# A second layer by seven products of halves: one batch's 8 group products become 14 half passes, and a first convolution tap moves to ScalarE

## The chip, the cores and the metric

One core of a Trainium2 chip runs the whole program. The metric is device time in microseconds (us); the profile gives one further execution of the same kernel.

## The reference

Two batches of 768 rows pass through three blocks in turn.

```python
x = banded_attention(q, k, v)             # 8 heads of 64 -> x: (2, 768, 512)
# block 2: feed-forward with a convolution and a gate
h = relu(x @ w_in)                        # (2, 768, 1024)
c = sum(conv_w[k] * shift(h, k - 1) for k in range(3))   # three taps along the rows
x2 = (h * sigmoid(c)) @ w_out             # (2, 768, 512)   <- the layer that changes
# block 3: spatial gating
h = relu(x2 @ w_in2); u, v = halves(h)    # 512 columns each
v = (v - mean) / sqrt(var + 1e-6)
out = (u * (w_spatial @ v + b)) @ w_out2  # (2, 768, 512)
```

All of it is float32. The products after attention are made of three products each: every operand is split into a rounded part ("hi", made by a cast on ScalarE) and its rest ("lo", a subtraction on VectorE), and TensorE adds hi x hi, hi x lo and lo x hi.

## The kernel before, in words

Every engine has its instructions written out in one fixed order; semaphores join the engines. TensorE's order after attention is: `second_layer(0)`, six `value_half` and eight `gate_half` of batch 0, `second_layer(1)`, six `value_half` and eight `gate_half` of batch 1, and then the spatial products (`mix`, `second_mix`) and `result`. A further branch (`general`) for masks that are not a narrow band is in the program and does not run here.

**Second layer before.** Features lie on the partitions, so 1024 features are KF = 8 tiles, the 512 outputs are KD = 4 tiles, and the 768 rows are two column parts c = 0 and c = 1 of 382 and 386 columns (SPLIT = 382). One group is one output tile of one part: 8 feature tiles x 3 matmuls in one PSUM bank. Eight groups make 192 matmuls per batch. `banks[n % 4]` holds group n, so group 4 takes the bank of group 0 and waits until `rest_of_x2(0)` has read it (L1790 and L1791). ScalarE's `round_x2` (L891) copies a bank to the hi part and VectorE's `rest_of_x2` (L1269) makes the lo part out of the bank and that copy.

**What feeds it.** For each feature tile and part, VectorE computes three taps (`taps`, L1245 and twice L1248), ScalarE a sigmoid (L879), VectorE the product with h (`gate`, L1255), ScalarE the hi part (`round_g`, L884), VectorE the lo part (`rest_of_g`, L1261). Gate number i runs over (batch, part, tile): 16 to 23 are batch 1, part 0, and 24 to 31 are part 1. The taps of batch 1, part 1 (`taps(3, m)`) stand on VectorE after the first four `rest_of_x2` of batch 0. The gates of batch 1 stand in a loop of sixteen steps s, mixed with the normalisation of batch 0's values: `row_stats` (L1274, L1276), `normalise_v` (L1281), `rest_of_v` (L1287). In that loop the statistics of value tiles 3, 4 and 5 stand at s = 9, 10, 11, in front of gates 25, 26, 27. ScalarE has its own copy of the loop: at s = 8 it does `relu_u(2)` (L909, the third gate half's bank) and then `relu_v(3)` (L898), which `row_stats(3)` waits for.

**The spatial product of batch 1** is already made by seven products of halves (`second_mix`). Its sums are made on GpSimd and it is not changed.

**Weights** come in 512 KB chunks through two staging buffers (`load_chunk`, L605); ScalarE rounds (`split_hi`, L845) and VectorE takes the rest (`split_lo`, L1340).

Of the kernel before, what the change touches and what calls it, by code (L numbers as in the profile page):

```python
# [4 lines left out]
F32 = mybir.dt.float32  # L5
# [83 lines left out]

SH = NT // 2  # L90
# [19 lines left out]
def build_program(nc, q, k0, k1, v0, v1, n_keys, weights, conv_w, b_spatial, out):  # L110
    ctx = ExitStack()
    with ctx:
# [11 lines left out]
        region("small", 3072)  # L124
# [43 lines left out]
        spare = small("spare", [P, 1])  # L168
        zeros = small("zeros", [P, 512], mybir.dt.bfloat16)
        assert small.used <= 3072  # L170
# [22 lines left out]
        c_width = (SPLIT, S - SPLIT)  # L193
        c_sb = [[put(f"c_sb{b}{c}", [P, KF, c_width[c]], F32, *c_home[b][c]) for c in range(2)] for b in range(B)]
        g_hi = [[put(f"g_hi{b}{c}", [P, KF, c_width[c]], F32R, *c_home[b][c]) for c in range(2)] for b in range(B)]
# [8 lines left out]
        vr = [put("vr0", [P, VR, DM], F32, "c1", KF * (S - SPLIT) * 4), put("vr1", [P, NT, DM], F32, "late")]  # L204
# [177 lines left out]
        b_in = {name: sem(f"{name}_in") for name in ("b11", "b12", "b21", "b22")}  # L382
# [119 lines left out]
        def gate_place(i):  # L502
            part, m = divmod(i, KF)
            b, c = divmod(part, 2)
            return b, c, m, half_cols(c)

        def half_cols(c):
            return (slice(0, SPLIT), slice(SPLIT, S))[c]
# [12 lines left out]

        def tap_no(kappa, m):
            return TAPS * (KF * kappa + m)
# [75 lines left out]
        def _(sp):  # L599
# [58 lines left out]
            for n in range(NW1 + 2, CHUNKS):  # L658
                if n == AFTER_WI + 2:
                    sp.wait_ge(x2_done, 2 * KD * B)  # L660
                    sp.dma_start(bsp[:], b_spatial.partition_broadcast(P)).then_inc(bsp_in, 16)
# [3 lines left out]
            for name, first, n in (("b12", 2, 3), ("b11", 0, 1), ("b22", 3, 2), ("b21", 1, 4)):  # L665
                chunk, at_col = divmod(first * SH * C, WCH)
                split = WCH - at_col
                sp.dma_start(t_raw_sb[n][:, 0:split], weights[AFTER_WI + chunk, :, at_col:WCH]).then_inc(b_in[name], 16)
                sp.dma_start(t_raw_sb[n][:, split:SH * C], weights[AFTER_WI + chunk + 1, :, 0:SH * C - split]
                             ).then_inc(b_in[name], 16)  # L670
# [9 lines left out]
        def _(pool):  # L680
# [82 lines left out]

            for i in range(B * NT):
# [13 lines left out]
            pool.wait_ge(b_in["b12"], 32)  # L778
            pool.wait_ge(b_in["b11"], 32)
            nc.gpsimd.tensor_tensor(t_raw_sb[1][:], t_raw_sb[3][:], t_raw_sb[1][:], ALU.subtract).then_inc(t_raw, 1)  # L780
            pool.wait_ge(t_raw, 1)
            pool.wait_ge(b_in["b22"], 32)
# [4 lines left out]
            pool.wait_ge(b_in["b21"], 32)  # L787
# [49 lines left out]
        def _(act):  # L837
# [38 lines left out]
            def sigmoid(i):  # L876
                b, c, m, _ = gate_place(i)
                act.wait_ge(tapped, tap_no(2 * b + c, m) + TAPS)
# [6 lines left out]

            def round_x2(i):
                n = i % (2 * KD)
                c, m = divmod(n, KD)
                cols = half_cols(c)
# [1214 lines left out]
```

## Time and profile before

| | |
|---|---|
| Median of 3 runs | 357.75 us (357.56 to 357.88) |
| The profiled execution's own time | 357.44 us |
| Its span (first to last instruction) | 355.6 us |
| Busy: TensorE / VectorE / ScalarE / GpSimd | 349.9 / 238.1 / 184.5 / 119.9 us |
| Granted TensorE clock | 1.000 |

Busy times are sums of an engine's instructions with overlaps counted once. The time outside the span, 357.44 - 355.6 = 1.84 us, is start and end of the program. In a timeline the start times matter as much as the durations: instructions of one engine are pipelined, so the distance from one start to the next, and not the duration, is what one more instruction costs.

### The profile page before, as it was taken

What the parts mean: (1) busy time and instruction counts of PE and PEld (TensorE: products, weight loads), DVE (VectorE), ACT (ScalarE), POOL (GpSimd) and SP (SyncE); (2) the same over time, 40 slices, a digit from 0 to 9 for tenths busy, and PEclk for the clock granted to TensorE, in tenths of its full rate; (3) what the DMA queues carried; (4) which work ended last, traced back from release to release, by engine and by line L of the source; (5) the groups of instructions that cost most, each with busy time, mean ns of one, the idle gap of its engine ahead of it and who ended that gap; (6) DMA issues with size and microseconds to landing.
All of it is one profiled execution on the core that took longest, in us unless ns stands there. A gap on an engine that the chain in (4) does not pass through costs nothing.

```text
span 355.6 us, 7412 instructions
## 1 busy us (share of the span) xinstructions
PE 349.9 (98%) x2872; PEld 319.0 (90%) x2873; DVE 238.1 (67%) x580; ACT 184.5 (52%) x459; POOL 119.9 (34%) x181
## 2 busy tenths in 40 slices
PE   8999999999999999999999999999999999999996
PEld 4558898999889999999889999998899999998885
DVE  6996898878876698689785860213965899964000
ACT  4987777777766688653374731113565017213212
POOL 4888897445554000000020300001465660224000
PEclk9999999999999999999999999999999999999999
DMA  7962342433314033213000000001154500001222
GB/s 225 394 242 68 111 130 75 127 117 114 113 47 164 2 118 121 78 42 118 0 2 0 1 2 0 2 0 45 65 173 124 203 0 2 0 0 65 107 101 93
DMA packets 13384, 30.12 MB, mean 85 GB/s; under 512 B 1696, under 2 KB 4768, under 8 KB 13344
## 3 DMA queue, kind: packets, MB, share of 16 engines
q1 hardware_dynamic: 13056, 29.46, 24.6%
q8 instruction: 24, 0.39, 0.4%
q10 hardware_dynamic: 288, 0.13, 0.2%
q14 instruction: 16, 0.13, 0.1%
HBM read 26.44 MB, written 3.15 MB: 83 GB/s over the span
## 4 chain that ended last, share of the span: by engine, by line
PE 88%; DVE 5%; POOL 5%; issue 1%; ACT 1%; DVEq 0%; ACTq 0%; POOLq 0%
PE bank L1775 19%; PE bank L1777 19%; PE bank L1776 19%; PE bank L1731 16%; PE bank L1710 4%; PE bank L1686 4%; PE bank L1640 3%; PE bank L1864 3%; POOL p_sb L720 2%; DVE p_sb L1211 2%; POOL w_lo L737 1%; DVE denom L1220 1%; PE bank L1742 1%; DVE c_sb L1248 1%; POOL w_hi L732 1%
## 5 line engine op out<-in xcount | busy, mean ns | idle before, releaser
L1731 PE MATMUL bank<-xT,w_hi 128*128 128x384 f32 x256 | 69.6, 345 | 0.0
L720 POOL TENSOR_SCALAR p_sb<-p_sb,denom 128x256 f32<-128x256 f32 (+1 forms) x96 | 47.8, 511 | 35.8 <-DVE denom L1222 35.8
L851 ACT ACTIVATE p_sb<-p_sb,row_min 128x256 f32<-128x256 f32 (+1 forms) x96 | 46.3, 487 | 14.8 <-DVE row_min L1211 14.8
L741 POOL TENSOR_SCALAR rstd<-mean_var 128x1 f32<-128x1 f32 x12 | 4.7, 389 | 128.8 <-DVE mean_var L1276 128.8
L1731 PEld LDWEIGHTS bank<-xT,w_hi 128*128 128x128 f32 x256 | 45.7, 188 | 0.6 <-issue 0.3
L1731 PE MATMUL bank<-xT,w_lo 128*128 128x384 f32 x128 | 44.1, 344 | 0.0
L1248 DVE SCALAR_TENSOR_TENSOR c_sb<-h_sb,conv_sb,c_sb 128x382 f32<-128x382 f32 (+1 forms) x64 | 42.3, 661 | 2.3
L1775 PE MATMUL bank<-g_hi,w_hi 128*128 128x386 f32 (+1 forms) x128 | 43.3, 338 | 0.0
L1777 PE MATMUL bank<-g_hi,w_lo 128*128 128x386 f32 (+1 forms) x128 | 43.2, 337 | 0.0
L1776 PE MATMUL bank<-g_lo,w_hi 128*128 128x386 f32 (+1 forms) x128 | 43.1, 336 | 0.0
L1211 DVE CUSTOM_DVE_ANT_0 p_sb<-bank,table 128x256 f32<-128x256 f32 (+1 forms) x96 | 33.0, 398 | 4.9 <-PE bank L1640 4.9
L1686 PE MATMUL bank<-ident,p_sb 128*128 128x128 f32 x176 | 29.0, 281 | 0.4 <-POOL p_sb L720 0.2
L859 ACT COPY pt_sb<-bank 128x512 f32<-128x512 f32 (+1 forms) x44 | 23.9, 543 | 8.4 <-PE bank L1686 8.0
L891 ACT ACTIVATE x<-bank 128x382 fp32r<-128x382 f32 (+1 forms) x16 | 7.9, 493 | 38.4 <-PE bank L1777 38.2
L916 ACT CAST gt_hi<-gt_raw 128x384 fp32r<-128x384 f32 x16 | 8.2, 513 | 35.8 <-DVE gt_raw L1299 19.1
L1686 PEld LDWEIGHTS bank<-ident,p_sb 128*128 128x128 f32 x176 | 20.3, 140 | 7.0 <-POOL p_sb L720 4.4
L1269 DVE TENSOR_TENSOR x<-bank,x 128x382 fp32r<-128x382 f32 (+1 forms) x16 | 8.7, 556 | 26.2 <-ACT x L891 26.2
L1776 PEld LDWEIGHTS bank<-g_lo,w_hi 128*128 128x128 f32 x128 | 24.2, 189 | 0.0
L1777 PEld LDWEIGHTS bank<-g_hi,w_lo 128*128 128x128 f32 x128 | 24.1, 189 | 0.0
L1731 PEld LDWEIGHTS bank<-xT,w_lo 128*128 128x128 f32 x128 | 24.1, 188 | 0.0
L1775 PEld LDWEIGHTS bank<-g_hi,w_hi 128*128 128x128 f32 x128 | 24.1, 188 | 0.0
L1710 PE MATMUL bank<-pt_sb,v_sb 128*64 128x128 f32 x352 | 23.2, 278 | 0.3 <-DVE pt_sb L1228 0.3
(141 smaller groups left out, 845.4 us busy)
## 6 DMA issues: line engine op xcount, KB each, us to landing
stage<-in_weights SPq DMA_DIRECT2D x17, 512.0 KB, 3.3
v_sb<-in_v SPq DMA_DIRECT2D x8, 390.0 KB, 3.8
k_sb<-in_k SPq DMA_DIRECT2D x8, 384.0 KB, 4.0
out_dram<-out_sb SPq DMA_DIRECT2D x11, 256.0 KB, 2.0
q_sb<-in_q SPq DMA_DIRECT2D x13, 192.0 KB, 2.4
v_sb<-in_v SPq DMA_DIRECT2D x6, 260.0 KB, 4.0
k_sb<-in_k SPq DMA_DIRECT2D x5, 256.0 KB, 3.6
stage_late<-in_weights SPq DMA_DIRECT2D x2, 512.0 KB, 10.5
```

Of the source, the lines that this page charges most:

```text
L720: nc.gpsimd.tensor_scalar(probs_h, probs_h, denom[:, u % SLOTS, h:h + 1], 1.0, ALU.mult, ALU.mult).then_inc(scaled, 1)
L851: nc.scalar.activation(p_sb[:, u % SLOTS, h, 0:n], p_sb[:, u % SLOTS, h, 0:n], ACT.Exp, bias=row_min[:, u % SLOTS, h:h + 1], scale=-1.0, a ...
L859: nc.scalar.copy(pt_sb[:, u % PT_SLOTS, :, 0:n], pt_ps(u)[:, :, 0:n]).then_inc(pt_in, 1)
L1211: nc.vector.tensor_tensor_reduce(out=p_sb[:, u % SLOTS, h, 0:n], in0=score_cols(u, h), in1=table[:, at_col:at_col + n], scale=slope(2 * hp ...
L1248: nc.vector.scalar_tensor_tensor(dst, src, w, dst, ALU.mult, ALU.add).then_inc(tapped, 1)
L1640: return nc.tensor.matmul(score_cols(u, h)[part * PART:(part + 1) * PART, near], queries[rows, at_query:at_query + PART], keys_t[rows, at_ ...
L1686: last = nc.tensor.transpose(pt_ps(u)[:, h, c:c + P], p_sb[:, u % SLOTS, h, c:c + P], ident[:])
L1710: last = nc.tensor.matmul(xt_ps[h * D:(h + 1) * D, tt * P:(tt + 1) * P], rows[:, h * DV:h * DV + D], pt_sb[:, u % PT_SLOTS, h, n * P:(n + ...
L1731: last = nc.tensor.matmul(h_bank(j)[:, 0:C], w, x, start=r == 0, stop=r == F1_GROUP - 1)
L1775: nc.tensor.matmul(ps, a_hi, b_hi, start=start, stop=False)
L1776: nc.tensor.matmul(ps, a_hi, b_lo, start=False, stop=False)
L1777: return nc.tensor.matmul(ps, a_lo, b_hi, start=False, stop=stop)
```

## The change

Batch 1's second layer is computed as a 2 x 2 block product with seven block products instead of eight. A is the weight (halves of the output tiles by halves of the features), B the gated activations (halves of the features by two column parts of now 384 columns each). A block product is two passes i = 0, 1 of 4 feature tiles x 3 matmuls. Sums of weight blocks S1 to S4 and of activation blocks T1 to T4 are made and split into hi and lo first, and the block results are put together from PSUM banks and copies.

What is added, moved and removed, by engine:

- **TensorE**: 14 passes of 12 matmuls in place of 8 groups of 24, in the order A11B11, A12B21, S4B22, S2T2, A22T4, S3T3, S1T1.
- **VectorE, the loop of sixteen steps**: gates 16 to 18 and the last `rest_of_x2` of batch 0 stand ahead of it; the sixteen `rest_of_g` of batch 1 leave it, with four `rest_of_g11` in it at s = 9 to 12. The sums S1, S3, S2, S4 stand in it at s = 3, 5, 7, 8, `rest_of_f2_s(4)` at s = 11 and `(2)` at s = 13, sums T1 at s = 9 to 12 and T3 at s = 13 to 15 and behind it.
- **VectorE, behind the loop**, from when batch 0's last gate half is done: four `rest_of_g21`, four T2 sums, four `rest_of_g22`, four T4 sums, `rest_of_f2_t(2)`, the sum c11, the other rests of T and S, and the sums and rests of the results.
- **VectorE, taps**: `taps(3, m)` has two instructions in place of three. **ScalarE** makes the first tap (`take_first_tap`, eight instructions, each with a per-partition scale), and they stand right behind `round_g(15)` and ahead of `round_x2(0)` of batch 0.
- **ScalarE**: `round_f2_s(4)` at s = 10 and `(2)` at s = 12; `round_g` 24 to 27 are left out; then the casts of T, S and the results, and copies of four pairs of banks.
- **GpSimd**: the two columns that part 0 gained get their three taps in ten small instructions of 128 x 8.
- **Sync's queue**: four loads of 512 KB (the weight blocks again) after batch 0's second layer; the loads of chunks 12 and 13 now wait for the last result sum of the layer.

```diff
+F2_PASSES = tuple((what, i) for what in ("A11B11", "A12B21", "S4B22", "S2T2", "A22T4", "S3T3", "S1T1") for i in range(MH))
...
+                if n == AFTER_WI:
+                    sp.wait_ge(x2_done, 2 * KD)
+                    for name, a, f, place_of in (("22", 1, 1, 1), ("21", 1, 0, 3), ("11", 0, 0, 2), ("12", 0, 1, 4)):
+                        sp.dma_start(f2_s_raw_sb[place_of][:],
+                                     weights[NW1 + MH * a:NW1 + MH * a + MH, :, f * FH * P:(f + 1) * FH * P
+                                             ].rearrange("m p n -> p m n")).then_inc(again_in[name], 16)
+
+                    sp.wait_ge(f2_summed, len(F2_SUMS))
...
+            for m in range(KF):
+                take_first_tap(m)
             for n in range(2 * KD):
                 round_x2(n)
...
+            for s in range(TG):
+                gate(2 * KF + s)
+            rest_of_x2(2 * KD - 1)
             for s in range(2 * KF):
                 if s < VR:
                     row_stats(s)
                 if NT + VR <= s < NT + 2 * VR:
                     row_stats(s - NT)
-                gate(2 * KF + s)
+                if s >= TG:
+                    gate(2 * KF + s)
...
-                if s >= 1:
-                    rest_of_g(2 * KF + s - 1)
+                if KF < s <= KF + FH:
+                    rest_of_g11(s - KF - 1)
+                    sum_f2_t(1, s - KF - 1)
+                if KF + FH < s:
+                    sum_f2_t(3, s - KF - FH - 1)
                 if 2 <= s < 2 + VR:
                     rest_of_v(s - 2)
+                if s in (3, 5, 7, 8):
+                    sum_f2_s(F2_S_SUMS[(3, 5, 7, 8).index(s)])
+                if s in (11, 13):
+                    rest_of_f2_s((4, 2)[s // 2 - 5])
...
+            sum_f2_t(3, FH - 1)
+
+            dve.wait_ge(u_done, 2 * KH)
+            for f in range(FH):
+                rest_of_g21(f)
+            for f in range(FH):
+                sum_f2_t(2, f)
+            for f in range(FH):
+                dve.wait_ge(f2_t_raw, f2_t_sum_no(3, f))
+                dve.wait_ge(f2_t_raw, f2_t_sum_no(2, f))
+                rest_of_g22(f)
+            for f in range(FH):
+                sum_f2_t(4, f)
+            dve.wait_ge(f2_t_raw, f2_t_sum_no(4, FH - 1))
+            rest_of_f2_t(2)
+            for i in range(MH):
+                sum_f2("c11", i)
+            rest_of_f2_t(4)
+            rest_of_f2_t(3)
+            rest_of_f2_s(3)
+            rest_of_f2_t(1)
+            for i in range(MH):
+                sum_f2("xr", i)
+            rest_of_f2_s(1)
...
+            def second_layer_by_halves():
+                pe.wait_ge(left_v, NT)
+                pe.wait_ge(g_lo_in, g_rest_no("g11", FH - 1))
+                for i in range(MH):
+                    f2_pass("X", i, w2_block(0, 0), lambda f: (g_hi[1][0][:, f, :], g11_lo[:, f, :]))
+                pe.wait_ge(g_lo_in, g_rest_no("g21", FH - 1))
+                for i in range(MH):
+                    f2_pass("Y", i, w2_block(0, 1), lambda f: (g_hi[1][0][:, FH + f, :], g21_lo[:, f, :]))
+                pe.wait_ge(left_u, 2 * KH)
+                pe.wait_ge(f2_s_lo_in, F2_S_SPLITS.index(4) + 1)
+                pe.wait_ge(g_lo_in, g_rest_no("g22", FH - 1))
+                for i in range(MH):
+                    f2_pass("R", i, w2_sum(4), lambda f: (g_hi[1][1][:, FH + f, :], g_lo_sb(FH + f, 1)))
+                pe.wait_ge(f2_s_lo_in, F2_S_SPLITS.index(2) + 1)
+                pe.wait_ge(f2_t_lo_in, f2_t_split_no(2, FH - 1))
+                for i in range(MH):
+                    pe.wait_ge(f2_summed, f2_sum_no("c11", i))
+                    f2_pass("X", i, w2_sum(2), f2_t(2), adding=True)
...
```

## Rows read from the trace of the kernel before

**Rows 1.** The page's busy time, share and instructions of each engine.

```profile
PE 349.9 (98%) x2872; PEld 319.0 (90%) x2873; DVE 238.1 (67%) x580; ACT 184.5 (52%) x459; POOL 119.9 (34%) x181
```

**Rows 2.** Waits of TensorE, whole span: total us, times, longest us.

```profile
PE bank L1742 <- POOL zeros L681: 1.3, 1, 1.3
...
```

**Rows 3.** Stages: us, busy PE, PEld, DVE, ACT, POOL; PEclk, DMA share, GB/s.

```profile
138.64:155.38 16.74, 16.74 (x98) 16.74 (x97) 12.34 (x23) 11.01 (x22) 0.00 (x0) 1.00 0.30 94
...
188.76:205.42 16.66, 16.66 (x97) 16.66 (x96) 10.78 (x25) 9.60 (x21) 3.43 (x6) 1.00 0.01 1
205.42:239.10 33.68, 33.68 (x193) 33.68 (x193) 8.85 (x17) 6.31 (x13) 0.00 (x0) 1.00 0.00 0
```

**Rows 4.** TensorE's timeline where group 4 of batch 0 begins.

```profile
155.38 0.34 PE L1775 MATMUL bank<-g_hi,w_hi 128*128 128x386 f32 x1
```

**Rows 5.** ScalarE's timeline at the same place: `round_g(15)`, then four `round_x2`.

```profile
152.76 0.52 ACT L884 CAST g_hi<-h_sb 128x386 fp32r<-128x386 f32 x1 [0.42 <-DVE h_sb L1255]
154.08 2.05 ACT L891 ACTIVATE x<-bank 128x382 fp32r<-128x382 f32 x4 [0.80 <-PE bank L1777]
```

**Rows 6.** VectorE's timeline there: `rest_of_x2`, taps of one tile, a weight rest.

```profile
154.60 2.12 DVE L1269 TENSOR_TENSOR x<-bank,x 128x382 fp32r<-128x382 f32 x4 [0.73 <-ACT x L891]
156.63 0.42 DVE L1245 TENSOR_SCALAR c_sb<-h_sb,conv_sb 128x386 f32<-128x386 f32 x1
157.08 1.28 DVE L1248 SCALAR_TENSOR_TENSOR c_sb<-h_sb,conv_sb,c_sb 128x386 f32<-128x386 f32 x2
158.28 1.22 DVE L1340 TENSOR_TENSOR wi_lo<-stage,wi_hi 128x1024 fp32r<-128x1024 f32 x1
```

**Rows 7.** ScalarE's timeline: exponentials with a per-partition operand, 128 and 256 wide; sigmoids.

```profile
59.66 0.40 ACT L851 ACTIVATE p_sb<-p_sb,row_min 128x128 f32<-128x128 f32 x1 [0.66 <-DVE row_min L1211]
...
61.91 0.51 ACT L851 ACTIVATE p_sb<-p_sb,row_min 128x256 f32<-128x256 f32 x1
62.31 0.20 ACT L851 ACTIVATION_READ_ACCUMULATOR p_sb<-p_sb,row_min 128x1 f32 x1
...
173.05 1.75 ACT L879 ACTIVATE c_sb<-c_sb 128x382 f32<-128x382 f32 x4
```

**Rows 8.** ScalarE's timeline: `relu_v(3)`, at s = 8 of its loop.

```profile
195.94 0.59 ACT L898 ACTIVATE vr<-bank 128x512 f32<-128x512 f32 x1
```

**Rows 9.** VectorE's timeline from `row_stats(3)`, s = 9, to the loop's end.

```profile
197.44 0.69 DVE L1274 BATCH_NORM_STATS2 stats<-vr 128x6 f32<-128x512 f32 x1
...
200.14 0.53 DVE L1255 TENSOR_TENSOR h_sb<-c_sb,h_sb 128x386 f32<-128x386 f32 x1
200.59 0.54 DVE L1281 TENSOR_SCALAR vr<-vr,mean_var,rstd 128x512 f32<-128x512 f32 x1
201.04 0.55 DVE L1261 TENSOR_TENSOR g_lo<-h_sb,g_hi 128x386 fp32r<-128x386 f32 x1
201.51 0.69 DVE L1274 BATCH_NORM_STATS2 stats<-vr 128x6 f32<-128x512 f32 x1
...
202.40 0.53 DVE L1255 TENSOR_TENSOR h_sb<-c_sb,h_sb 128x386 f32<-128x386 f32 x1
...
203.78 0.68 DVE L1287 TENSOR_TENSOR vn<-vr,vn 128x512 fp32r<-128x512 f32 x1
204.38 0.55 DVE L1255 TENSOR_TENSOR h_sb<-c_sb,h_sb 128x386 f32<-128x386 f32 x1
...
209.34 1.22 DVE L1261 TENSOR_TENSOR g_lo<-h_sb,g_hi 128x386 fp32r<-128x386 f32 x2
```

**Rows 10.** VectorE's timeline: a sum, and a second that reads the first's output.

```profile
306.39 0.55 DVE L1325 TENSOR_TENSOR t_a<-bank,bsp 128x384 f32<-128x384 f32 x1
307.04 0.56 DVE L1333 TENSOR_TENSOR gt_raw<-bank,t_a 128x384 f32<-128x384 f32 x1
```

**Rows 11.** GpSimd's timeline: a small two-input instruction beside VectorE's at 201.04.

```profile
200.80 0.73 POOL L744 TENSOR_TENSOR rstd<-rstd,minus_half 128x1 f32<-128x1 f32 x1
```

**Rows 12.** The page's DMA issues: KB each, median us to landing.

```profile
stage<-in_weights SPq DMA_DIRECT2D x17, 512.0 KB, 3.3
```

More of the change, by code:

```diff
@@ L81 @@
 HR = 4
+FH = KF // 2
+MH = KD // 2
+F2_PASSES = tuple((what, i) for what in ("A11B11", "A12B21", "S4B22", "S2T2", "A22T4", "S3T3", "S1T1") for i in range(MH))
+F2_COPIES = tuple((what, i) for what in "yrvx" for i in range(MH))
+F2_SUMS = tuple((what, i) for what in ("c11", "xr", "c21", "c22", "c12") for i in range(MH))
+F2_BLOCKS = tuple((what, i) for what in ("c11", "c21", "c22", "c12") for i in range(MH))
+F2_S_SUMS, F2_S_SPLITS = (1, 3, 2, 4), (4, 2, 3, 1)
+F2_T_SUMS, F2_T_SPLITS = (1, 3, 2, 4), (2, 4, 3, 1)
+EDGE_STEPS = 2 * TAPS + 4
+AGAIN_A, AGAIN_B = 16, 16 + 32
 SH = NT // 2
@@ L998, in _ @@
                     relu_v(s - NT - 2 + VR)
-                if s >= 1:
+                if s >= 1 and not KF <= s - 1 < KF + FH:
                     round_g(2 * KF + s - 1)
+                if s in (10, 12):
+                    round_f2_s((4, 2)[s // 2 - 5])
                 if 2 <= s < 2 + VR:
@@ new lines, in sum_f2_s @@
+            def sum_f2_s(n):
+                s1, s2, s3, s4 = (f2_s_raw_sb[i][:] for i in range(1, 5))
+                wait_if(dve, f2_s_raw, F2_S_SUMS.index(n))
+                if n == 1:
+                    dve.wait_ge(again_in["22"], AGAIN_A)
+                    dve.wait_ge(again_in["21"], AGAIN_A)
+                    last = nc.vector.tensor_tensor(s1, s3, s1, ALU.add)
+                elif n == 3:
+                    dve.wait_ge(again_in["11"], AGAIN_A)
+                    last = nc.vector.tensor_tensor(s3, s2, s3, ALU.subtract)
+                elif n == 2:
+                    last = nc.vector.tensor_tensor(s2, s1, s2, ALU.subtract)
+                else:
+                    dve.wait_ge(again_in["12"], AGAIN_A)
+                    last = nc.vector.tensor_tensor(s4, s4, s2, ALU.subtract)
+                last.then_inc(f2_s_raw, 1)
@@ L1272, in row_stats, with rest_of_f2 @@
+            def rest_of_f2(what, i):
+                a, c = int(what[1]) - 1, int(what[2]) - 1
+                raw = f2_copy["y"][i][:] if what == "c11" else xq_raw[a, c][:, 1, i, :]
+                dve.wait_ge(x2_hi_in, 2 * KD + F2_BLOCKS.index((what, i)) + 1)
+                nc.vector.tensor_tensor(xq[a, c][:, 1, i, :], raw, xq[a, c][:, 0, i, :].bitcast(F32), ALU.subtract
+                                        ).then_inc(x2_lo_in, 1)
             def row_stats(i):
@@ L1808, in second_layer, with f2_pass, multiply @@
                     x2_parts(b, n, range(KF))
+            def f2_pass(bank, i, lhs, rhs, adding=False):
+                def multiply(w, moving, start, stop):
+                    if adding:
+                        return nc.tensor.matmul(f2_bank(bank, i), w, moving, start=False, stop=False,
+                                                skip_group_check=True)
+                    return nc.tensor.matmul(f2_bank(bank, i), w, moving, start=start, stop=stop)
+                for f in range(FH):
+                    (w_hi, w_lo), (moving_hi, moving_lo) = lhs(i, f), rhs(f)
+                    multiply(w_hi, moving_hi, f == 0, False)
+                    multiply(w_hi, moving_lo, False, False)
+                    last = multiply(w_lo, moving_hi, False, f == FH - 1)
+                last.then_inc(x2_done, 1)
```

312 lines of the change are left out of this document (266 added, 46 removed).

## The prediction

> **What bounds the kernel now.** I read the page's busy table first: TensorE is busy 98% of the span and nobody else over 67% [rows 1]. Then the chain that ended last, which is TensorE for 88% of the span, and the waits of TensorE: its longest in the whole execution is 1.3 us at the start [rows 2]. Then the stages. From the start of batch 0's second layer at 138.64 to the end of batch 1's at 239.10 TensorE has no gap at all; batch 1's layer takes 33.68 us for 192 matmuls, 0.1754 us each, and the 96 gate matmuls, which are 384 wide as the new ones will be, take 16.66 us, 0.1735 each [rows 3]. So a matmul saved there is 0.175 us saved, and equally any wait put in front of TensorE there is paid in full, because nothing behind it has slack to give back. The question is whether VectorE and ScalarE, which have room on average, have it at the moments that count. For that I read their timelines at two seams: around 155 us, and from 196 us to the start of batch 1's layer at 205.42.
>
> **The gain on TensorE.** 14 x 12 = 168 matmuls for 192. At 0.174 (between the two rows above, nearer to the 384-wide one) the layer takes 29.2 us unstalled, against 33.68: -4.5 us. At 0.1754 it would be -4.2.
>
> **First seam: the eight first taps on ScalarE.** Group 4 of batch 0 begins at 155.38 without a gap [rows 4]. It needs bank 0 free, that is `rest_of_x2(0)`, which began at 154.60 [rows 6], 0.52 after `round_x2(0)` at 154.08 [rows 5]. ScalarE has little room ahead of that: `round_g(15)` begins at 152.76 and frees the engine for the next instruction 0.41 later, at 153.17 (0.41 is the distance of the sigmoids: 1.75 us for four, less 0.52 for the last, over three [rows 7]). Now eight taps stand there.
> What one costs: no such instruction is in the trace. From below, a sigmoid 382 wide, 0.41 apart. From above, the exponential, which also has a per-partition operand from SBUF: 0.40 us at 128 wide and 0.51 at 256, so 0.62 at 384; the next instruction behind the 256-wide one starts 0.40 after it, which with the same 0.11 for the width gives 0.51 apart [rows 7]. I take 0.51, because the tap has that operand and the sigmoid has not.
> Then `round_x2(0)` begins at 153.17 + 8 x 0.51 = 157.25, VectorE's rest at 157.77 and, 0.56 later plus 0.04 for the signal, TensorE at 158.37: a stall of 3.0 us in place of none. With 0.41 it is 2.2.
> The Trainium skill, ScalarE: Activation LUTs, section What ACT_TABLE_LOAD costs, states that a pointer operand adds about 93 ns to an ACTIVATE; eight would be 0.74 us on top of the sigmoid's price, 2.9 instead of 2.2 us of stall, and the exponential's rows agree with it.
> The two instructions left of a tile's taps still save VectorE 8 x 0.45 (156.63 to 157.08 [rows 6]) = 3.6 us, but it then waits no less for TensorE's value tiles, so this covers the 3.0 us by which it starts late and gives nothing more.
> The edge columns on GpSimd are ten small instructions begun at about 139; VectorE's instruction at 201.04 ran in its usual 0.55 beside a 0.73 us one of GpSimd's [rows 9, 11]. I price them at nothing; if each held VectorE for 0.1 us, ScalarE's `round_g(15)` would be 1.0 us later and the stall 1.0 us longer. They are done some 10 us before the first sigmoid of batch 1, which now waits for them too, and ScalarE's new wait for the weight splits is met at about 164. The later seams move with the first.
>
> **Second seam: VectorE before A12B21.** `row_stats(3)` waits for `relu_v(3)`, which ScalarE does behind the third gate half, so it is timed by TensorE: 195.94 + 0.59 [rows 8], plus 0.04. VectorE is idle before it also in the new order: the four S sums cost 4.6 us and the eight `rest_of_g` that leave give 3.8. So VectorE's chain starts at 196.57 + 3.0 = 199.6. The four loads for S start when the layer of batch 0 ends at 172.4 + 3.0; four times 3.3 us [rows 12] is 188.6 even one after the other, in front of S4 at about 195.
> From `row_stats(3)` on, VectorE before was solid: 197.44 to 210.56 [rows 9], made of three statistics (0.89), seven gates (0.45 to 0.47), three normalisations (0.45), eight rests of g (0.47) and three of v (0.60), in all 12.9 us. None of it is removed up to the fourth `rest_of_g21`; there are eight rests of g again (four g11, four g21). Added are eight sums T1 and T3 (8 x 0.47 = 3.8) and two rests of S (2 x 1.14 = 2.3; 1.22 us long [rows 6], less the 0.08 by which such instructions overlap). T1 reads what g11 must be done with: the spacing of a dependent pair is 0.65 and not 0.47 [rows 10], I take 0.15 more for each of four, 0.6. Sum: 12.9 + 3.8 + 2.3 + 0.6 = 19.6 us, to 219.2.
> TensorE meanwhile: it finishes batch 0's gates at 205.42 + 3.0 = 208.4. A11B11 needs the fourth g11. Up to there VectorE has three statistics 2.7, four gates 1.8, three normalisations 1.4, four g11 at 0.62, three T1 1.4, one rest of S 1.1 and one of v 0.6: 11.5 us, to 211.1. Stall 2.7. The two passes take 4.2, to 215.3; g21 is there at 219.2. Stall 3.9.
> So the layer begins 2.7 us late and loses 3.9 in it.
>
> **Behind A12B21.** With X = 219.2 TensorE has 12 passes of 2.09 = 25.1 us. VectorE behind X: four T2, four g22, four T4, 0.15 to wait, four rests, the sum c11 = 16 x 0.47 + 0.15 + 0.56 = 8.2; TensorE wants it after 4 passes, 8.4. Then c11, eight rests of T4 and T3, S3 and T1's four, and the sum xr: to 16.1, wanted at 16.7. ScalarE's casts (0.41 each) end before these. The last results of columns 0 to 383 are read while S1T1's two passes run, and of the others under three value tiles. All covered, but the first by 0.2 us: I count nothing and keep 0.3 for the range. Sync loads chunk 12 about 1.6 us into the value phase, 3.3 us to land, before ScalarE's split at about 6; nothing.
>
> **Sum.** The layer ends at 219.2 + 25.1 = 244.3 instead of 239.10: +5.2. In terms: +3.0 + 2.7 + 3.9 - 4.5 = +5.1. Everything behind runs as before. Against the profiled execution 357.44 + 5.15 = 362.6; the median lies 0.3 above it: 362.9.
>
> **Rivals.**
> The other side (faster): VectorE and ScalarE keep up, only TensorE's count matters: 357.75 - 4.5 = 353.3. For it: both are below 70% busy [rows 1]. Against it: the two orders above. It decides where all stalls together are under 4.5 us; the g21 one alone is already 215.95 - (205.42 + 4.2) = 6.3 us with no tap stall at all (chain from 196.57, two stalls together). It would need VectorE's added 6.7 us to be 4.6 us less. Chance 0.04; no measurable change 0.02.
> The taps cost nothing (the bank's wait is somehow met): then only VectorE's chain, X = 196.57 + 19.6 = 216.2, end at 241.3, +2.2: 359.9. For it: ScalarE is 52% busy; against: [rows 4, 5]. Chance 0.11; between it and the forecast lies the stall of 2.2 us (362.1).
> The granted clock falls. Before it is 1.00 in every stage [rows 3], but the longest gap was 1.3 us [rows 2], and I forecast three of 2.7 to 3.9. If the clock falls to the lower level (1.2 of 2.4 GHz) for about one pass of 12 matmuls after one stall, that is +2.1 us, 365.0; twice, 367. Chance 0.18.
> The Trainium skill, TensorE: Matmul & The Clock Gate, section Why this matters for your kernels, warns that idle gaps between bursts of matmuls bring the clock back to half; by it the 3.9 us stall is at risk and the time would be the 365.0 of this rival. No row of this trace shows a gap so long.
> My forecast as it stands: 0.65.
>
> **Numbers.** 362.9. The ends: 359.7 (taps hidden, 359.9, with a little room) and 365.2 (one fall of the clock, or edge columns 1.0, the tight wait 0.3 and dependent pairs at 0.18 more together). The likeliest case alone: 362.0 (tap spacing 0.41, matmul 0.1735) to 364.2. Chances: faster by over 0.2% (0.7 us, about what a measurement of this kernel tells from no change) 0.04, within 0.02, slower 0.94.
>
> **What the profile after would show.** First seam: TensorE idle about 3.0 us at 155.4, released by VectorE's `rest_of_x2(0)`, with eight ScalarE copies 0.51 apart in front. Then all stages up to the gate halves as long as before. VectorE solid from about 199.6 to past 219. Two waits of TensorE on `g_lo`, before the first and before the third pass, 2.7 and 3.9 us. After that 12 passes in 25.1 us with no wait over 0.3. From 244 to the end as before. I am wrong if VectorE is idle in that stretch, if TensorE's stalls before A12B21 add up to less than 8, or if the clock row is below 1.00.

## The result, and the profile after

The changed kernel takes 363.51 us (median of 4 runs, 362.73 to 365.95), the kernel before beside it 357.65 (4 runs, 357.09 to 357.88): a ratio of 1.0178, 95% interval 1.0126 to 1.0229, 1.8% slower. The forecast was 362.9, the range 359.7 to 365.2. Six more runs on another occasion gave 365.41 (362.86 to 367.07), so this kernel scatters by more than 1%; the one before scatters by 0.2% beside it, and by 0.4% over all its runs (356.73 to 358.32). The reason is told below. The execution profiled after the change took 364.04 us, its span is 362.2, so 1.84 us lie outside it, as before.

The page's busy time of each engine after the change; it answers to [rows 1]. TensorE has 24 matmuls fewer and is busy 1.5 us less, though its share falls to 96%; VectorE has gained 24.6 us and ScalarE 16.1.

```profile
PE 348.4 (96%) x2848; PEld 317.0 (88%) x2849; DVE 262.7 (73%) x618; ACT 200.6 (55%) x491; POOL 122.4 (34%) x191
```

The waits of TensorE after the change (total us, times, longest us), which answer to [rows 2]. Three new ones stand ahead of the 1.3 us wait at the start, all released by VectorE: the one before group 4 of batch 0 (the tap stall), and those in front of A11B11 and A12B21 (the second and the third stall).

```profile
PE bank L2095 <- DVE x L1451: 2.8, 1, 2.8
PE bank L2134 <- DVE g_lo L1457: 2.5, 1, 2.5
PE bank L2134 <- DVE g_lo L1462: 2.1, 1, 2.1
PE bank L2062 <- POOL zeros L782: 1.3, 1, 1.3
```

TensorE's timeline at the three places and at the end of the layer. The first answers to [rows 4]. What to read is the distance of the starts.

```profile
154.95 0.34 PE L2097 MATMUL bank<-g_hi,w_lo 128*128 128x382 f32 x1
158.12 0.69 PE L2095 MATMUL bank<-g_hi,w_hi 128*128 128x386 f32 x1 [2.83 <-DVE x L1451]
158.60 0.53 PE L2096 MATMUL bank<-g_lo,w_hi 128*128 128x386 f32 x1
158.93 0.52 PE L2097 MATMUL bank<-g_hi,w_lo 128*128 128x386 f32 x1
...
161.41 0.34 PE L2096 MATMUL bank<-g_lo,w_hi 128*128 128x386 f32 x1
...
209.52 0.34 PE L2097 MATMUL bank<-x,wi_lo 128*128 128x384 f32 x1
212.34 0.54 PE L2134 MATMUL bank<-g_hi,w_hi 128*128 128x384 f32 x1 [2.48 <-DVE g_lo L1457]
...
218.00 0.34 PE L2134 MATMUL bank<-g_hi,w_lo 128*128 128x384 f32 x1
220.41 0.44 PE L2134 MATMUL bank<-g_hi,w_hi 128*128 128x384 f32 x1 [2.07 <-DVE g_lo L1462]
...
245.73 0.39 PE L2095 MATMUL bank<-wi_hi,xq 128*128 128x512 f32 x1
```

Without a wait the next matmul starts 0.17 us behind the last one. So group 4 was due at 155.12 and began at 158.12 (3.00 us late), A11B11 at 209.69 and 212.34 (2.65), A12B21 at 218.17 and 220.41 (2.24). Behind the first stall matmuls start 0.32 apart instead of 0.17, until 161.41: the granted clock is down to half, which is the lower of its two levels (1.2 of 2.4 GHz). Such a stretch is called a fall below. The stages of TensorE after the change, in the columns of [rows 3] (PEclk is the seventh value), show the same:

```profile
158.12:161.41 3.29, 3.29 (x11) 3.29 (x12) 3.25 (x6) 1.81 (x4) 0.00 (x0) 0.52 0.02 5
205.00:209.60 4.60, 4.60 (x28) 4.53 (x27) 4.29 (x9) 3.35 (x6) 1.55 (x3) 1.00 0.00 0
212.34:218.17 5.83, 5.83 (x24) 5.68 (x24) 5.83 (x11) 1.58 (x4) 0.00 (x0) 0.71 0.02 4
220.41:245.73 25.32, 25.32 (x145) 25.32 (x145) 20.91 (x41) 14.72 (x31) 0.00 (x0) 1.00 0.00 1
```

The ten matmuls begun from 158.12 to 161.41 would take 1.75 us at 0.175 each; they took 3.29, so the first fall costs about 1.53 us. The same comes out when it is counted to 209.69: from group 4 to the layer it is 51.57 us, against 50.04 from 155.38 to 205.42 before [rows 3, 4]. The two passes at 212.34 take 5.83 us. The same 24 matmuls take 4.16 where the clock stays up (the combined version below), so this fall costs about 1.66.

With these, the end of the layer is added up from the trace: it lies at 245.73, and before at 239.10 [rows 3]. TensorE reaches batch 0's second layer 0.26 earlier (138.38 for 138.64): -0.26; tap stall +3.00; first fall +1.53; second stall +2.65; second fall +1.66; third stall +2.24; and 33.68 us of matmuls replaced by 4.16 + 25.32 = 29.48: -4.2. Sum +6.62, measured +6.63. The run is 6.60 us longer, so nothing is gained or lost behind the layer.

ScalarE's timeline at the first seam and at `relu_v(3)`, which answer to [rows 5] and [rows 8]:

```profile
152.52 0.52 ACT L1003 CAST g_hi<-h_sb 128x386 fp32r<-128x386 f32 x1 [0.42 <-DVE h_sb L1437]
152.94 4.16 ACT L1006 ACTIVATE c_sb<-h_sb,conv_sb 128x384 f32<-128x384 f32 x8
157.00 0.47 ACT L1037 ACTIVATE x<-bank 128x382 fp32r<-128x382 f32 x1
...
199.94 0.59 ACT L1044 ACTIVATE vr<-bank 128x512 f32<-128x512 f32 x1
```

The eight first taps run from 152.94 to the `round_x2(0)` at 157.00: 4.06 us, 0.51 each, with the freed bank behind them in the same queue. VectorE's timeline, its `rest_of_x2(0)`, `row_stats(3)` and what ends the second and third stall ([rows 6, 9]):

```profile
157.50 0.56 DVE L1451 TENSOR_TENSOR x<-bank,x 128x382 fp32r<-128x382 f32 x1 [3.88 <-ACT x L1037]
...
200.56 0.69 DVE L1549 BATCH_NORM_STATS2 stats<-vr 128x6 f32<-128x512 f32 x1 [3.78 <-ACT vr L1044]
...
211.64 0.55 DVE L1457 TENSOR_TENSOR g_lo<-h_sb,g_hi 128x384 fp32r<-128x384 f32 x1
212.30 0.56 DVE L1485 TENSOR_TENSOR h_sb<-h_sb 128x384 f32<-128x384 f32 x1
...
218.40 1.95 DVE L1462 TENSOR_TENSOR g_lo<-h_sb,g_hi 128x384 fp32r<-128x384 f32 x4
```

At 157.50 VectorE had been idle for 3.88 us, and at 200.56 for 3.78: it is 73% busy on average and has nothing to do in both places, since what could be done stands behind what it waits for. From 200.56 on it is solid, and `g_lo` is done at 212.2 and 220.35. The chain from `row_stats(3)` to the fourth `rest_of_g21` takes 19.8 us.

### The profile page after: what moved, and what is told of

Same layout as the page of the kernel before. It is cut to its first block and busy times, and to the rows that moved or that the text cites. A ratio compares the mean times of both kernels' runs of the same rounds, so it can differ in the third digit from the quotient of the medians.

```text
span 362.2 us, 7513 instructions
## 1 busy us (share of the span) xinstructions
PE 348.4 (96%) x2848; PEld 317.0 (88%) x2849; DVE 262.7 (73%) x618; ACT 200.6 (55%) x491; POOL 122.4 (34%) x191
## 5 line engine op out<-in xcount | busy, mean ns | idle before, releaser
L1428 DVE SCALAR_TENSOR_TENSOR c_sb<-h_sb,conv_sb,c_sb 128x382 f32<-128x382 f32 (+2 forms) x56 | 37.3, 666 | 2.0
L2095 PE MATMUL bank<-g_hi,w_hi 128*128 128x382 f32 (+1 forms) x64 | 22.4, 350 | 2.8 <-DVE x L1451 2.8
L2030 PEld LDWEIGHTS bank<-pt_sb,v_sb 128*64 128x64 f32 x352 | 18.8, 136 | 4.6 <-issue 3.5
L2097 PE MATMUL bank<-g_hi,w_lo 128*128 128x382 f32 (+1 forms) x64 | 22.2, 347 | 0.0
L2096 PE MATMUL bank<-g_lo,w_hi 128*128 128x382 f32 (+1 forms) x64 | 22.1, 346 | 0.0
L990 ACT ACTIVATE h_sb<-bank 128x384 f32<-128x384 f32 x32 | 15.5, 485 | 10.1 <-PE bank L2051 10.0
L1003 ACT CAST g_hi<-h_sb 128x384 fp32r<-128x384 f32 (+2 forms) x28 | 14.3, 510 | 12.1 <-DVE h_sb L1437 12.0
L1615 DVE TENSOR_TENSOR w_lo<-stage,w_hi 128x1024 fp32r<-128x1024 f32 (+1 forms) x11 | 16.2, 1471 | 5.8 <-ACT w_hi L962 5.8
L2097 PE MATMUL bank<-w_hi,vn 128*128 128x384 f32 x60 | 20.2, 336 | 0.0
```

The lines of the kernel that those rows point to most:

```text
L1428: nc.vector.scalar_tensor_tensor(dst, src, w, dst, ALU.mult, ALU.add).then_inc(tapped, 1)
L2030: last = nc.tensor.matmul(xt_ps[h * D:(h + 1) * D, tt * P:(tt + 1) * P], rows[:, h * DV:h * DV + D], pt_sb[:, u % PT_SLOTS, h, n * P:(n + ...
L2095: nc.tensor.matmul(ps, a_hi, b_hi, start=start, stop=False)
L2096: nc.tensor.matmul(ps, a_hi, b_lo, start=False, stop=False)
L2097: return nc.tensor.matmul(ps, a_lo, b_hi, start=False, stop=stop)
```

## The experiments

The kernel before was run beside each group of kernels: 357.61 us (13 runs) beside the first four, 358.01 (7 runs) beside the next four, and 357.8 (17 runs) beside the last two. Ratios are to that kernel, with their 95% intervals.

**The taps alone moved back.** All three taps of batch 1, part 1 are on VectorE again, everything else as in the change.

```
-            for m in range(KF):
-                take_first_tap(m)
             for n in range(2 * KD):
                 round_x2(n)
...
-                    if kappa == 3 and i < 2:
-                        if i == 1:
-                            dve.wait_ge(first_tap, m + 1)
-                            nc.vector.scalar_tensor_tensor(dst, src, w, dst, ALU.mult, ALU.add).then_inc(tapped, 1)
-                    elif i == 0:
+                    if i == 0:
                         nc.vector.tensor_scalar(dst, src, w, None, ALU.mult).then_inc(tapped, 1)
...
```

> The changed kernel with the taps of batch 1's second part made on VectorE again, three instructions a tile, and no first tap on ScalarE. Theory (three seams): the 2.9 us stall of TensorE before group 4 of batch 0 goes, because ScalarE's first copy of the x2 banks is no longer behind eight taps; the clock cannot fall there; the two stalls at batch 1's layer stay at about 2.6 and 3.9 us (or 2.2 after a fall of the clock in between). Time about 359.8 us: 362.8 - 3.0. Rival (VectorE is the bound throughout, the taps moved to ScalarE help it): VectorE's 3.6 us of work comes back and the time stays at 362.8 or rises.

360.25 us (359.89 to 360.4), ratio 1.0071 (1.0054 to 1.0088). The tap stall is gone and the other two stay, as the waits of TensorE in this version show:

```profile
PE bank L2128 <- DVE g_lo L1451: 2.5, 1, 2.5
PE bank L2128 <- DVE g_lo L1456: 2.1, 1, 2.1
```

What follows: the tap stall is worth about 3 us of the 5.9 by which the changed kernel is longer. The rest is what the other two stalls cost beyond the 4.2 us that the fewer matmuls bring. 360.25 is close to the 359.9 that the prediction's second rival gave to a kernel whose taps cost nothing. The mean clock is 0.995 in all four runs; in the profiled one the fall lies behind the second stall, where the third covers it.

**The taps on ScalarE, but behind the bank copies.** The eight taps stand behind the fourth `round_x2` in groups of two, two and four.

```
-            for m in range(KF):
-                take_first_tap(m)
             for n in range(2 * KD):
                 round_x2(n)
+                if n == KD - 1:
+                    take_first_tap(0)
+                    take_first_tap(1)
                 if n >= KD - 1:
                     sigmoid(2 * KF + n - KD + 1)
+                if n == KD:
+                    for m in range(4, KF):
+                        take_first_tap(m)
                 if n in (KD - 1, KD):
                     split_hi(NW2 + n - KD + 3)
+                if n == KD - 1:
+                    take_first_tap(2)
+                    take_first_tap(3)
```

> The changed kernel with the eight first taps still on ScalarE but behind the first four copies of the x2 banks instead of ahead of them. Theory: the place and not the work is what costs; no stall before group 4, time equal to that of the kernel with the taps back on VectorE within 0.5 us, about 359.8 us. Rival (ScalarE is short of time there whatever the order): VectorE's taps wait for ScalarE, x2 comes late for the third value tile, and a stall of 1 us or more shows there; time above 361.

360.9 us (360.19 to 361.38), ratio 1.0081 (1.0064 to 1.0099). The first seam has no wait. So it is the place and not the work: the same eight instructions, moved behind four copies, bring no stall there. The last two stalls are left, and in the profiled execution it is the third that the fall follows, where nothing covers it: its span is 359.6 us, that of the version above 358.1. The waits of TensorE, the stretches behind the second (PEclk 1.00) and behind the third (0.60), and the first matmuls of A11B11 and A12B21:

```profile
PE bank L2141 <- DVE g_lo L1469: 3.6, 1, 3.6
PE bank L2141 <- DVE g_lo L1464: 2.5, 1, 2.5
```

```profile
208.00:212.00 4.00, 3.87 (x22) 3.90 (x23) 3.91 (x7) 0.68 (x2) 0.00 (x0) 1.00 0.03 6
216.00:220.00 4.00, 3.80 (x13) 3.80 (x14) 4.00 (x10) 1.87 (x4) 0.00 (x0) 0.60 0.00 0
```

```profile
208.13 0.42 PE L2141 MATMUL bank<-g_hi,w_hi 128*128 128x384 f32 x1 [2.48 <-DVE g_lo L1464]
...
216.20 0.44 PE L2141 MATMUL bank<-g_hi,w_hi 128*128 128x384 f32 x1 [3.63 <-DVE g_lo L1469]
```

The two starts are 8.07 us apart, and so they are in the changed kernel (212.34 and 220.41), where the clock fell in between. So a fall behind the second stall costs nothing: the third wait is shorter by what it takes. The medians of this version and the one above differ by 0.65 us; an uncovered fall in some of the runs would make that, but only one run of each has a profile.

**Only VectorE's order changed.** The taps stay where the change put them. In the loop of sixteen steps five gates of batch 1, in place of three, stand ahead of the loop, so that no gate is queued behind the statistics of value tiles 3 to 5; g11 and T1 stand at s = 5 to 8, T3 at s = 9 to 12. No instruction is added or removed.

```
-            for s in range(TG):
+            for s in range(GATES_AHEAD):
                 gate(2 * KF + s)
...
-                if s >= TG:
-                    gate(2 * KF + s)
+                if GATES_AHEAD + s < 2 * KF:
+                    gate(2 * KF + GATES_AHEAD + s)
...
-                if KF < s <= KF + FH:
-                    rest_of_g11(s - KF - 1)
-                    sum_f2_t(1, s - KF - 1)
-                if KF + FH < s:
-                    sum_f2_t(3, s - KF - FH - 1)
+                if 5 <= s < 5 + FH:
+                    rest_of_g11(s - 5)
+                if NT + VR <= s < NT + VR + FH:
+                    sum_f2_t(3, s - NT - VR)
...
+                if 5 <= s < 5 + FH:
+                    sum_f2_t(1, s - 5)
...
-            sum_f2_t(3, FH - 1)
```

> The changed kernel with VectorE's loop reordered and nothing else: five gates in place of three ahead of the loop, all gates of batch 1 two steps and more earlier, g11 and T1 at steps 5 to 8, T3 at steps 9 to 12. The same instructions. Theory: VectorE has 3.8 us idle in front of the statistics of value tile 3 and some 4 us before, and work that waits for nothing was queued behind those statistics; moved ahead it removes the stall before the layer (2.6 us) and most or all of that before the third pass (3.9 us). The tap stall of 2.9 us stays, with its chance of a fall of the clock (1.4 us). Time 356.5 to 358.5 us. Rival (the sheer amount of added VectorE work sets it): the stalls only move to the second-layer passes behind, time above 361.

358.44 us (10 runs, 356.63 to 359.91), ratio 1.0014 (0.9997 to 1.0032): no change that can be told from the kernel before, and 5.1 us less than the changed kernel's 363.51. Of its waits the tap stall stays, that before A11B11 is gone and that before A12B21 shrinks to 0.2:

```profile
PE bank L2096 <- DVE x L1452: 2.8, 1, 2.8
...
PE bank L2135 <- DVE g_lo L1463: 0.2, 1, 0.2
```

So the second stall (2.65 us in the profile) and the third (2.24, and 3.9 with the fall that it covers) came from the order in which VectorE's instructions stand, and not from their number: VectorE does the same work here. Eight of the ten runs have a clock of 0.990 to 0.995, so the median still holds a fall.

**TensorE kept busy through the stalls.** 12, 11 and 16 matmuls of a bank of zeros, 512 wide and bfloat16, stand in front of the three waits. They write a bank in which no result stands at that time.

```
+            def fill(n):
+                for _ in range(n):
+                    nc.tensor.matmul(banks[7][:], zeros[:, 0:P], zeros[:], start=True, stop=True)
...
+                        if b == 0 and n == KD:
+                            fill(12)
                         pe.wait_ge(x2_lo_in, n + 1 - KD)
...
+                fill(11)
                 pe.wait_ge(g_lo_in, g_rest_no("g11", FH - 1))
...
+                fill(16)
                 pe.wait_ge(g_lo_in, g_rest_no("g21", FH - 1))
```

> The changed kernel with 12, 11 and 16 matmuls of zeros (128x512, bf16) put on TensorE in front of the three waits, into a bank that is free; they fit in the stalls and change no result. Theory: TensorE's idle gaps of 2.5 to 3 us let the granted clock fall to half for some 3.3 us; the fall after the tap stall costs 1.4 us, the one after the second stall is covered by the third stall. With the gaps filled the clock is 1.000 in every run, the three waits last as long (2.9, 2.6, 3.9 us), and the time is 362.5 to 362.9 in every run, without the spread of 362.7 to 366.0. Rival (the falls are no matter of idle gaps): clock below 1 and the spread stay.

363.25 us (362.57 to 363.55), ratio 1.0147 (1.0129 to 1.0166). The granted clock is 0.999 or 1.0 in all four runs, and the waits left are 0.2 to 0.3 us. The time is that of the changed kernel in its best runs (362.7 to 363.1), because the stalls are as long as they were and only hold work that is worth nothing. So the stalls themselves account for what the change loses at full clock, and the fall of the clock for what is above about 363.

**Both: VectorE's order and the taps behind the copies.** The two edits above together.

> VectorE's loop reordered and the first taps behind the first four copies of the x2 banks. Theory: the terms add up; no stall of TensorE above 0.4 us between 138 us and the end of batch 1's layer, clock 1.000, the layer in 29.3 to 29.6 us instead of 33.7, everything behind it as in the kernel before. Time 353.4 us (357.6 - 4.3), from 353.0 to 354.0. Rival (a further stall takes the place of those removed, in the passes behind A12B21, or in the value phase through the later loads of chunks 12 and 13): 355 us or more.

353.91 us (353.77 to 354.31), ratio 0.9891 (0.9874 to 0.9907): 1.1% faster than the kernel before, with an interval that is clear of 1. The clock is 0.998 to 1.0 in all four runs. The layer in its stages, the columns as above: 4.16 us of the first line are the first two passes (24 matmuls from 205.65, the last begun at 209.64), then comes a wait of 0.19, and the second line is the other twelve passes.

```profile
205.65:209.97 4.32, 4.32 (x25) 4.00 (x24) 4.25 (x8) 2.77 (x7) 0.00 (x0) 1.00 0.00 0
210.16:235.49 25.33, 25.33 (x144) 25.33 (x145) 20.94 (x41) 14.73 (x31) 0.00 (x0) 1.00 0.00 1
```

The layer lasts 29.84 us for 33.68. That is what the seven products bring where TensorE is fed: 3.84 us, the 4.2 of the matmuls less 0.35 by which A12B21 begins late at that wait.

**The price of the pointer.** The scale of a first tap is a pointer to one weight for each partition. Here it is the number 0.5. This leaves the first tap's weight out; only the time is wanted.

```
-... ACT.Copy, scale=conv_sb[:, m, 0:1]
+... ACT.Copy, scale=0.5
```

> The changed kernel, but the first tap multiplies by the number 0.5 instead of by the per-partition weight from SBUF. Theory (the per-partition operand costs about 0.1 us an instruction): the eight copies stand 0.41 us apart instead of 0.51, the stall before group 4 is 2.1 us instead of 2.9. Rival (it is the width or the engine's pace): spacing and stall unchanged.

One run, 365.05 us. ScalarE's timeline, to set beside the 4.16 us for eight above:

```profile
153.07 3.41 ACT L1006 ACTIVATE c_sb<-h_sb 128x384 f32<-128x384 f32 x8
```

Less the last one's 0.52, seven distances are 2.89 us: 0.41 each, against 3.64 / 7 = 0.52 with the pointer (the starts in the changed kernel, 152.94 to 157.00, give 0.51). So the pointer costs about 0.1 us on each instruction (0.09 by the starts, 0.11 by the distances), and the tap stall is shorter by about the eightfold, 0.7 us (a wait of 2.1 for 2.8). The run is nevertheless longer than the changed kernel's first median, since in this execution the clock fell three times. So the single time doesn't show the edit's worth; the waits and the distances do. The three falls:

```profile
157.00:161.00 4.00, 3.50 (x13) 3.50 (x14) 3.96 (x7) 2.34 (x5) 0.00 (x0) 0.67 0.02 4
212.00:216.00 4.00, 4.00 (x16) 4.00 (x16) 4.00 (x7) 0.52 (x1) 0.00 (x0) 0.62 0.03 6
219.00:223.00 4.00, 3.10 (x10) 3.10 (x11) 4.00 (x9) 1.86 (x4) 0.00 (x0) 0.60 0.00 0
```

**The taps alone, in the kernel before.** Its eight groups of 24 matmuls are kept, and only the first taps of the last part go to ScalarE, 386 wide and at the same place, ahead of `round_x2(0)`.

```
+            for m in range(KF):
+                take_first_tap(m)
             for n in range(2 * KD):
                 round_x2(n)
```

> The kernel before with one part of the change alone: the first tap of batch 1's second part on ScalarE, eight instructions 128x386 ahead of the first copy of an x2 bank. Theory: TensorE stalls 2.9 us before group 4, nothing behind gives it back: 360.6 us with the clock at full, and 1.4 to 1.8 us more in runs in which the granted clock falls to half behind the gap (mean clock 0.995): 362.2. Rival (VectorE's 3.6 us saved come back as time): 357.6 or less.

361.83 us (361.05, 361.43, 362.23, 362.26), ratio 1.011 (1.009 to 1.013): this one step costs 3.8 us by itself. 3.0 to 3.4 us of it are the stall (the two runs with the granted clock at 0.998 and 0.999), and in the two others, at 0.994, the fall comes on top, 1.0 us more between the middles of these pairs. Its wait of TensorE is that of the changed kernel:

```profile
PE bank L1789 <- DVE x L1283: 2.8, 1, 2.8
```

**VectorE's order with all taps on VectorE.** The reordered loop, with the taps moved back as in the first experiment.

> VectorE's loop reordered and all three taps on VectorE. Theory: VectorE has the 3.6 us for the taps, since it is idle for 3.9 us behind them until the first value tile; but it makes five gates there too, so up to 0.3 us may be late. Time within 0.4 us of that with the taps on ScalarE behind the copies, 353.4 to 353.9 us: the part of the change that moves the taps is worth nothing. Rival (VectorE needs that relief for the order to work): 355 us or more.

353.9 us (353.72 to 354.2), ratio 0.9886 (0.987 to 0.9903), the same as with the taps on ScalarE behind the copies, 353.91. So moving the first taps gains nothing even where it costs nothing: VectorE has room for all three taps there.

**The order, and TensorE busy through the tap stall.** The reordered loop with 12 matmuls of zeros in front of group 4's wait.

```
+                        if b == 0 and n == KD:
+                            fill(12)
                         pe.wait_ge(x2_lo_in, n + 1 - KD)
```

> The kernel with VectorE's loop reordered (taps still ahead of the copies, so its one stall of 2.9 us before group 4 is there), with 12 matmuls of zeros on TensorE in front of that wait. Theory: in the reordered kernel the clock fell to half behind that stall in eight of ten runs, which took 358.4 us in the middle, and did not in two, which took 356.6 and 357.2. With the gap filled the stall stays and the clock does not fall: 356.6 to 357.2 us in every run, mean clock 1.000 or 0.999. Rival (the slower runs have another cause that goes along with the clock): 358.4 us stays.

356.86 us (12 runs, 356.4 to 357.4), ratio 0.9977 (0.9967 to 0.9987), against 358.44 without the filling. TensorE's timelines, with the filling and without it:

```profile
155.67 2.54 PE L2097 MATMUL bank<-zeros 128*128 128x512 bf16 x11
158.44 0.44 PE L2100 MATMUL bank<-g_hi,w_hi 128*128 128x386 f32 x1 [0.23 <-DVE x L1452]
158.72 0.34 PE L2101 MATMUL bank<-g_lo,w_hi 128*128 128x386 f32 x1
```

```profile
158.45 0.69 PE L2096 MATMUL bank<-g_hi,w_hi 128*128 128x386 f32 x1 [2.83 <-DVE x L1452]
158.94 0.53 PE L2097 MATMUL bank<-g_lo,w_hi 128*128 128x386 f32 x1
```

Group 4 starts at the same time, 158.44 and 158.45, so the stall is unchanged; what goes is the fall behind it, 1.6 us. The clock is 0.998 to 1.0 in 12 of 12 runs, and without the filling in 2 of 10. Those two runs, 356.63 and 357.23, are as long as the filled ones. One of the ten runs without it (359.91, clock 0.990) has the clock of two falls, though only one wait over 2 us is in the profile; where its second fall lies is not known.

Against the 353.91 of the combined version the tap stall itself is then worth 2.95 us, or 3.1 by the two ratios, since the two were run beside different groups.

**The changed kernel once more.** No edit; more runs and a second profile.

> The changed kernel once more, unchanged, for more runs with their clocks. Theory: 362.7 us in the middle of the runs of mean clock 0.995 (one fall, behind the second stall, covered by the third), 364.1 at 0.991 (also one behind the tap stall), 365.6 or so at 0.986 (a third). Rival (the time does not go by how often the clock fell): no such steps.

365.41 us (6 runs, 362.86 to 367.07), ratio 1.0202 (1.0163 to 1.024). The mean granted clock of a run sorts all ten runs of this kernel, of both occasions: 0.995 in four (362.73, 362.86, 362.99, 363.12), 0.991 in two (364.04, 364.95), 0.986 in four (365.86, 365.95, 366.79, 367.07). 3.3 us at half clock lower the mean over 362 us by 0.0046, so these are one, two and three falls, by this estimate. The two profiled executions bear it out: the first had 0.991 and shows two, this one had 0.986 and shows three, one behind each stall:

```profile
158.00:162.00 4.00, 3.75 (x14) 3.75 (x15) 3.96 (x8) 2.08 (x4) 0.00 (x0) 0.67 0.02 4
...
214.00:216.00 2.00, 2.00 (x8) 2.00 (x7) 2.00 (x4) 0.51 (x1) 0.00 (x0) 0.50 0.01 4
222.00:224.00 2.00, 2.00 (x8) 2.00 (x8) 2.00 (x6) 1.04 (x3) 0.00 (x0) 0.50 0.00 0
```

Its TensorE timeline behind the tap stall; the distance goes from 0.18 to 0.32 only at 159.47:

```profile
158.25 0.45 PE L2095 MATMUL bank<-g_hi,w_hi 128*128 128x386 f32 x1 [2.83 <-DVE x L1451]
...
159.47 0.52 PE L2095 MATMUL bank<-g_hi,w_hi 128*128 128x386 f32 x1
159.79 0.52 PE L2096 MATMUL bank<-g_lo,w_hi 128*128 128x386 f32 x1
```

## Why the prediction was right, and where it was not

| Step | Forecast | Measured |
|---|---|---|
| Distance of the first taps on ScalarE | 0.51 | 0.51 |
| Tap stall | +3.0 | +3.00 (profile); 2.95 (runs) |
| `row_stats(3)` begins | 199.6 | 200.56 |
| VectorE solid from there to g21 | 19.6 | 19.8 |
| Stall before A11B11 | +2.7 | +2.65 |
| Stall before A12B21 | +3.9 | +2.24, and 1.66 taken up by slow passes |
| 168 matmuls for 192 | -4.5 | -4.2 |
| Clock | 1.00 (chance of a fall: 0.18) | one to three falls in every run |
| Time | 362.9 | 363.51 and 365.41 |

**The number, and luck.** The stalls and the gain were forecast to within 0.3 us each, so 362.9 stands on a sound account of what happens at full clock: with all three gaps filled the kernel takes 363.25. That the first median of 363.51 was so near is luck in part. Two of its four runs had only one fall, which cost nothing; the six later runs, most with more, have a median of 365.41, outside the range that ended at 365.2.

**The taps.** Right in mechanism and size, shown four times: by the waits, by moving them back (to 360.25), by moving them behind the copies (no wait at that seam), and by making this edit alone in the kernel before (361.83). 0.51 a tap came from the exponential's rows, and the other end, 0.41, is what the same instruction takes without the pointer. The Trainium skill, ScalarE: Activation LUTs, section What ACT_TABLE_LOAD costs, gives 93 ns for a pointer operand. The trace agrees, with 0.09 to 0.11 us.

**What the taps free on VectorE.** The prediction said that the two instructions left save VectorE time but give nothing. Shown: 353.91 with the first taps on ScalarE behind the copies and 353.9 with them on VectorE, both in the reordered loop.

**The edge columns.** Ten instructions of GpSimd were to start at 139 and to cost VectorE nothing. That held: VectorE's rests beside them take their usual 0.56 us, and `round_g(15)` begins 14.14 us behind the start of batch 0's layer (138.38 to 152.52), where it was 14.12 before (138.64 to 152.76 [rows 5]). The first six in GpSimd's timeline, and VectorE beside them:

```profile
139.22 2.05 POOL L870 TENSOR_TENSOR edge<-h_sb,conv_sb 128x8 f32<-128x8 f32 x6 [23.82 <-ACT h_sb L990]
```

```profile
139.51 0.56 DVE L1443 TENSOR_TENSOR g_lo<-h_sb,g_hi 128x382 fp32r<-128x382 f32 x1 [0.28 <-ACT g_hi L1003]
```

**VectorE's chain.** 19.8 us for 19.6. It started 1.0 us later than forecast; the first fall, 1.53, less the 0.26 by which this execution was ahead, would give 1.3, and the other 0.3 isn't explained. In the prediction's argument against its faster rival, 215.95 should be 216.2, its own 196.57 + 19.6; nothing hangs on the difference. The passes behind A12B21 were covered, also the one with 0.2 us to spare: between 220.41 and 245.73 the profile lists no wait of TensorE.

**The gain.** The prediction took 0.174 us for a matmul and had 0.1754 as its other end. The passes took 25.32 / 144 = 0.1758, so the other end was right, and the gain is 4.2.

**The step that failed is the clock.** The forecast let it stay at full rate, though three stalls of 2.7 to 3.9 us were forecast and the trace before had no gap over 1.3 us to judge by. A rival with a chance of 0.18 had it fall once, at a price of 2.1 us, or twice. The ten runs of the changed kernel show one to three falls in every one, and the clock row is below 1.00, which the prediction named as a sign that it is wrong. Another such sign was stalls up to A12B21 of less than 8 us together: they are 7.9, and 9.5 with the 1.66 that the fall took out of the third. The rival had the event right, but its price of 2.1 was over-sized, and one thing was missing in it too: where the next stall waits for VectorE, the fall is free. The one behind the second stall made A11B11 1.66 us longer and the third stall as much shorter; the two passes with their wait take 8.07 us with it and without it. Behind the tap stall it costs 1.0 to 1.6 us (1.53 in the profile, 1.6 by the filling, 1.0 in the kernel with the taps alone). The four runs with one fall, 362.7 to 363.1, take no longer than the kernel with its gaps filled, 362.57 to 363.55. Which stall it followed there is not shown, since neither profiled execution was one of them; that it cost nothing points to the second. The runs with three are 3 to 4 us longer: a fall behind the third stall is uncovered too (in the second profile it lies at 220.8 to 224.2). The Trainium skill, TensorE: Matmul & The Clock Gate, section Why this matters for your kernels, warns of idle gaps between matmuls. Here gaps shorter than those it warns of brought the fall too: in the changed kernel TensorE's waits were 2.1, 2.5 and 2.8 us where it fell, all shorter than the stall that the prediction held at risk. The measurement decides.

**The rivals.** The faster one, 353.3, is refuted by the stalls. It holds as an account of what the change is worth without them: 353.9 measured, once two lists of instructions were put in another order. The taps cost nothing: refuted by the waits. Its 359.9 is near what was measured when the taps were moved back, 360.25.

What decides whether the clock falls behind a given stall is open. The same wait of 2.8 us was followed by a fall in eight of ten runs of the reordered kernel and in two of four of the kernel with the taps alone.

## What to carry to other kernels

Where every engine has a fixed order, read what an added instruction stands in front of: eight cheap taps ahead of the copy that frees a bank cost 3.0 us, and behind it nothing. An operation count that drops on the busiest engine pays only once the other engines' order feeds it: the same instructions took 363.5 us as first ordered, and 353.9 when the work that waits for nothing was put ahead of work timed by TensorE, on VectorE and on ScalarE. And a gap of 2 to 3 us on TensorE can have a second price, the clock behind it, which is to be counted only for gaps that no later wait covers.

## What the runs showed of the hardware

- TensorE's waits of 2.1 to 3.6 us were followed by the granted clock at half in 11 of the 15 cases that the profiles hold; behind the tap stall matmuls ran 0.32 us apart instead of 0.175 for 3.29 us. The waits of 0.2 and 0.3 us, and that of 1.3 at the start, were not, in any profile. Matmuls of zeros in the gap kept the clock at 0.998 to 1.0 in 12 of 12 runs.
- A fall need not begin where the gap ends. In the first profile the clock was at half from the first matmul behind the tap stall (158.12); in the second that matmul came at 158.25 and the distances went to 0.32 only at 159.47.
- The fall is not certain: the same kernel has it at a given gap in some executions and not in others (behind the wait of 2.8 us in eight of ten runs of the reordered kernel, in two of four with the taps alone). This widened the spread of the changed kernel to 362.7 to 367.1, where the combined version has 353.77 to 354.31.
- A VectorE instruction that waits until the one just before it is done starts 0.66 us behind it at 384 wide (211.64 and 212.30 above, where the T1 sum overwrites what `rest_of_g11` reads). It is the same distance as where the second reads the first's output (0.65 [rows 10]); four rests that don't wait for one another are 0.47 apart (218.40: 1.95 us for four, less 0.55 for the last, over three). The forecast's 0.62 for this pair was 0.04 short.
- A fall can hide behind the next stall, so the mean clock of a run does not tell its cost: at 0.995 it cost nothing in one kernel (362.7 to 363.1, for 363.25 with the gaps filled) and about 1.5 us in another (the reordered one: 358.3 to 358.7 for 356.6 to 357.2).
